# Low halves of the expert weights shared between VectorE and GpSimd

### What does this kernel compute?

```python
def _moe2_ref(x, w_gate, w_output_gate, w1, w2):     # x: 3072 x 512, w1: 8 x 512 x 1024, w2: 8 x 1024 x 512
    ...
    for e in range(E):
        mask = e_idx == e
        h = np.maximum(x[mask] @ w1[e], 0.0)
        ye = h @ w2[e]
        out[mask] = gate_w[mask, None] * eom[mask, e, None] * ye
```

### What does the change do?

From expert 1 on, GpSimd makes the low halves of pieces 4 to 7, and VectorE those of pieces 0 to 3. GpSimd counts its pieces on a semaphore of its own, on which TensorE and ScalarE wait for them; it makes all four ahead of the store of the first tile's results. The first pair of experts is taken out of the loop over pairs, on all engines.

```diff
+        def wait_lo(eng, e, q):
+            if isinstance(e, int) and e == 0:
+                eng.wait_ge(we_lo, q + 1)
+            elif q < KC:
+                eng.wait_ge(we_lo, SPLITS + KC * (e - 1) + q + 1)
+            else:
+                eng.wait_ge(we_lo_pool, (SPLITS - KC) * (e - 1) + q - KC + 1)
...
-            with eng.Fori(0, E // 2 - 1) as ep:
+            pair(0)
+            with eng.Fori(1, E // 2 - 1) as ep:
                 pair(ep)
             pair(E // 2 - 1)
...
+            def weights_lo(e, par, q):        # GpSimd
+                pool.wait_ge(we_hi, SPLITS * e + q + 1)
+                c = PIECE * q
+                pool.tensor_tensor(wset[par][:, 1, c:c + PIECE], stage[:, c:c + PIECE], wset[par][:, 0, c:c + PIECE],
+                                   ALU.subtract).then_inc(we_lo_pool, 1)
+
+            def expert(e, par):
                 n, first = expert_table(pool, e)
+                if not (isinstance(e, int) and e == E - 1):
+                    for q in range(KC, SPLITS):
+                        weights_lo(e + 1, 1 - par, q)
                 with pool.Fori(0, n) as i:
+                    store_y(first + i)
...
             def load_weights(e, pieces):      # ScalarE
                 for q in pieces:
-                    act.wait_ge(we_lo, SPLITS * (e - 1) + q + 1)
+                    wait_lo(act, e - 1, q)
                     c = slice(PIECE * q, PIECE * (q + 1))
                     act.dma_start(stage[:, c], w_exp[bass.ds(e, 1), :, c]...).then_inc(we_in[q], 16)
...
                 pieces(0, 1)                  # VectorE
                 hidden_lo(s, 0)
-                pieces(2, 3, 4)
+                pieces(2, 3)
                 hidden_lo(s, 1)
                 slot_lo(s + 1)
-                pieces(5, 6, 7)
                 rows_y(s)
```

More of the change, by code:

```diff
@@ L297, in build @@
         we_first = sem("we_first")
+        we_lo_pool = sem("we_lo_pool")
         xg_in = sem("xg_in")
@@ L564, in _, with store_y @@
                 pad(pool, e, pad_out)
-            with pool.Fori(0, E) as e:
+            def weights_lo(e, par, q):
[4 more added lines that the diff above has]
+            def expert(e, par):
                 n, first = expert_table(pool, e)
+                if not (isinstance(e, int) and e == E - 1):
+                    for q in range(KC, SPLITS):
+                        weights_lo(e + 1, 1 - par, q)
                 with pool.Fori(0, n) as i:
[L568 to L574, removed]
+                    store_y(first + i)
+            def store_y(s):
+                pool.wait_ge(idx_ready, s + 1)
+                pool.sem_inc(alone_pool, 1)
+                pool.indirect_dma_start(
+                    out=out[:, :], out_offset=bass.IndirectOffsetOnAxis(ap=out_idx[:, 0:1], axis=0),
+                    in_=yrow[:, :], in_offset=None, bounds_check=N - 1, oob_is_err=False).then_inc(y_stored, 16)
+                pool.wait_ge(y_stored, s * 16 + 16)
+                pool.sem_inc(yrow_free, 1)
+            expert(0, 0)
+            expert(1, 1)
+            with pool.Fori(1, E // 2 - 1) as ep:
+                expert(2 * ep, 0)
+                expert(2 * ep + 1, 1)
+            expert(E - 2, 0)
+            expert(E - 1, 1)
         @block.tensor
@@ L828, in expert_up @@
                         if first and half == 0:
-                            pe.wait_ge(we_lo, SPLITS * e + c + 1)
+                            wait_lo(pe, e, c)
                         for a, b in PASSES:
@@ L849, in expert_down @@
                         if first and c % 2 == 0:
-                            pe.wait_ge(we_lo, SPLITS * e + KC + c // 2 + 1)
+                            wait_lo(pe, e, KC + c // 2)
                         if c % 4 == 0:
```

### What does the profiler show before the change?

How to read it: one execution, slowest core, us unless ns; L and a number is a source line. 1 busy time by engine, 2 the same in 40 slices (tenths; PEclk the granted TensorE clock), 3 DMA queues, 4 the chain that set the end, 5 groups by cost and what they waited for, 6 DMA issues and landing times.

```text
span 1202.4 us, 18753 instructions
## 1 busy us (share of the span) xinstructions
PE 1101.2 (92%) x5816; PEld 948.6 (79%) x5817; DVE 735.3 (61%) x1828; ACT 539.3 (45%) x1207; POOL 229.8 (19%) x352
## 2 busy tenths in 40 slices
PE   3569999999989999999999999967989999899996
PEld 3458888988978988988988989955867778677875
DVE  5678987787776787787787762354464322734221
ACT  4456655555445455455455442244454222634221
POOL 2332222232222132131231220041000000000000
PEclk9989999999999999999999999987989999999998
DMA  5323421131131221221121103028272311631110
GB/s 168 100 87 123 157 69 46 56 96 42 60 94 44 61 83 54 61 76 60 56 80 60 41 31 140 1 105 294 97 276 93 134 44 38 218 129 35 44 41 20
DMA packets 40751, 105.56 MB, mean 88 GB/s; under 512 B 5662, under 2 KB 13854, under 8 KB 40672
## 3 DMA queue, kind: packets, MB, share of 16 engines
q1 hardware_dynamic: 26016, 53.95, 14.6%
q10 hardware_dynamic: 9936, 36.18, 8.9%
q0 software_dynamic: 4720, 14.46, 3.1%
HBM read 89.85 MB, written 15.76 MB: 88 GB/s over the span
## 4 chain that ended last, share of the span: by engine, by line
PE 73%; DVE 13%; issue 5%; ACT 5%; POOL 1%; DMA 1%; ACTq 1%; DVEq 0%; POOLq 0%; SPq 0%
PE triple L664 18%; PE triple L650 17%; PE triple L831 13%; PE double L854 12%; PE double L590 3%; PE triple L841 3%; PE triple L622 2%; PE double L679 1%; DVE kl L1135 1%; DVE xsum L1223 1%; PE triple L611 1%; PE triple L820 1%; DVE rmax L1168 1%; DVE double L1162 1%; ACT x2row L958 1%
## 5 line engine op out<-in xcount | busy, mean ns | idle before, releaser
L650 PE MATMUL triple<-xthi,wset 128*128 128x384 f32 x1024 | 290.8, 344 | 7.3 <-DVE xtlo L1227 4.3
L664 PE MATMUL triple<-wset,h2hi 128*128 128x512 f32 x768 | 248.4, 404 | 6.8 <-ACT x2row L958 6.6
L650 PEld LDWEIGHTS triple<-xthi,wset 128*128 128x128 f32 x1024 | 189.4, 190 | 14.7 <-DVE xtlo L1227 7.6
L854 PE MATMUL double<-wset,eht 128*128 128x512 f32 x672 | 176.6, 404 | 0.2
L831 PE MATMUL triple<-wset,ext 128*128 128x512 f32 x672 | 173.9, 409 | 1.6 <-DVE ext L1454 1.6
L650 PE MATMUL triple<-xtlo,wset 128*128 128x384 f32 x512 | 173.5, 339 | 0.0
L664 PEld LDWEIGHTS triple<-wset,h2hi 128*128 128x128 f32 x768 | 136.3, 188 | 31.4 <-ACT x2row L958 5.0
L831 PEld LDWEIGHTS triple<-wset,ext 128*128 128x128 f32 x672 | 128.6, 195 | 30.6 <-issue 1.9
L664 PE MATMUL triple<-wset,h2lo 128*128 128x512 f32 x384 | 151.5, 395 | 0.0
L949 ACT ACTIVATE r<-triple 128x384 f32<-128x384 f32 x128 | 62.4, 488 | 197.9 <-PE triple L650 197.8
L854 PEld LDWEIGHTS double<-wset,eht 128*128 128x128 f32 x672 | 122.5, 190 | 27.4 <-issue 2.9
(11 more groups left out here) (171 smaller groups left out, 1688.0 us busy)
## 6 DMA issues: line engine op xcount, KB each, us to landing
raw_qk<-qk SPq DMA_DIRECT2D x64, 454.0 KB, 3.3
stage<-w_exp ACTq DMA_DIRECT2D x56, 512.0 KB, 5.5
raw_v<-v SPq DMA_DIRECT2D x64, 128.0 KB, 2.1
xg<-expert_rows SPq DMA_DIRECT2D x29, 257.0 KB, 2.7
mlp_stage<-w_mlp ACTq DMA_DIRECT2D x13, 512.0 KB, 3.7
stage<-w_exp SPq DMA_DIRECT2D x8, 512.0 KB, 6.4
raw_vs<-vs SPq DMA_DIRECT2D x8, 256.0 KB, 2.9
expert_rows<-pad_row POOLq DMA_DIRECT2D x7, 257.0 KB, 5.1
```

What stands on the lines that cost most here:

```text
L650: mm = pe.matmul(up[j % 2][:, 0:BT], w_in[:, a, j // 2, c, P * (j % 2):P * (j % 2) + P], xt[par][b][:, c, :], start=c == 0 and (a, b) == P ...
L664: mm = pe.matmul(acc[q][:, :], h2[a][:, j % 2, P * q:P * q + P], w_out[:, b, j, :], start=j == 0 and (a, b) == PASSES[0], stop=j == NJ - 1 ...
L854: mm = pe.matmul(yps[:, :], eht[a][:, P * c:P * c + P], w2[par][:, b, c, :], start=c == 0 and (a, b) == PASSES[0], stop=c == FC - 1 and (a ...
```

### How fast was the old version?

| | before |
|---|---|
| time, median of 3 runs | 1202.44 us (1200.33 to 1202.73) |
| profiled execution: time, span | 1204.03 us, 1202.4 us |
| PE busy | 1101.2 us (92%) |
| DVE busy | 735.3 us (61%) |
| ACT busy | 539.3 us (45%) |
| POOL busy | 229.8 us (19%) |
| low halves, L1413 on DVE, x62 | 73.4 us, 1221 ns each |
| high halves, L1046 on ACT, x64 | 65.3 us, 1054 ns each |

### What happened to the run time?

Run time went up by 2.1%.

| | before | after |
|---|---|---|
| time, median | 1202.59 us (1200.33 to 1204.78, 4 runs) | 1227.89 us (1227.14 to 1230.2, 4 runs) |
| ratio to before, 95% interval | | 1.0214 (1.0190 to 1.0237) |
| profiled execution: time, span | | 1227.14 us, 1225.5 us |
| PE busy | | 1106.3 us (90%) |
| DVE busy | | 718.1 us (59%) |

What follows compares the result with a forecast made beforehand. TensorE was taken to set the expert phase's pace, with in-order ScalarE right behind it. 1202.4 us plus 17 for the late ReLU and 6 for the clock made 1225 us, range 1217 to 1232.

Steps and rivals of the forecast that it cites:

- GpSimd's price: Low halves of pieces 4 to 7 in the expert phase: GpSimd needs 2.38 us a piece, against 1.22 on VectorE.
- The chain of pieces 5, 6 and 7: GpSimd makes these low halves one behind the other from 1050.72, 3 x 2.38 = 7.14 us, to 1057.86.
- The delay of the ReLU: ScalarE's last reload issue holds the following tile's ReLU 2.8 us and TensorE waits: six experts, 17 us.
- The clock: TensorE's matmuls run slower after the new waits: 4 experts x 1.5 = 6 us, maybe nothing or 10.
- VectorE's relief: Per expert, four 1.22 us pieces leave VectorE, unawaited by TensorE; without held ReLU at most 8.5 us gain, chance faster 0.03.

### Why was the prediction right?

**The main cause.** The slowdown of 25.3 us comes from ScalarE's being held in program order. It issues the reload of the staging buffer only when the low half of each piece is made, GpSimd ends the last one about 3 us later than VectorE did, the first ReLU of the next tile stands behind that issue, and TensorE waits for the ReLU: six times, 25.6 us in all, where before it was twice and 6.8 us. In the four of these tiles that had no such wait before, its clock falls behind it, which costs another 7 us. With those issues given to GpSimd instead of ScalarE, and GpSimd's pieces left as they were, the kernel took 1205.19 us (ratio to before 1.0020, interval 1.0010 to 1.0029). With GpSimd's pieces taken away and ScalarE held by a useless copy of 2.76 us in the same six places, it took 1221.64 us, 19.5 more than before. So the hold is nearly all of the loss, and enough for most of it. With two of the four pieces back on VectorE, and the last issue so less late, it took 1209.27 us.

**GpSimd's price, right.** The prediction took 2.38 us for a piece from two that GpSimd made for the first expert. The 28 that it now makes for the later experts averaged 2424 ns, against 1221 on VectorE:

```profile
L579 POOL TENSOR_TENSOR wset<-stage,wset 128x1024 fp32r<-128x1024 f32 x28 | 67.3, 2424 | 58.9 <-ACT wset L1077 58.9
```

The Trainium skill, GPSIMD Engine Reference, section Engine selection, says that GpSimd is about twice as slow on elementwise work with two inputs; the trace agrees, 1.99 times. The chain of pieces 5, 6 and 7 that the last issue waits for was put at 7.14 us and took 7.14 in expert 5.

**The delay of the ReLU, right.** Forecast was 2.8 us late in six experts, 17 us. In the second tiles of experts 0, 2, 3 and 5 TensorE's time grew by 19.84 us, of which 7.20 are longer matmuls (58.01 us busy, for 50.81 before) and 12.64 are waiting, 3.16 for each. The first tiles of experts 2 and 5, which stand behind an expert of one tile, grew by 5.51 us. There the wait for the ReLU, which was there before, rose from 3.75 to 6.40 and from 3.01 to 6.42 us, about 6 us together. So the six delays cost nearly 19 us, 3.1 for each. That ScalarE waits at the issue itself is read from the trace: its last issue ends 0.50 us behind GpSimd's last piece. The Trainium skill, DMA: Bandwidth & Descriptors, section Anatomy of one DMA — SWDGE (gpsimd) path, says that the transfer engines do not wait on semaphores and that the wait is the issuing sequencer's; the trace agrees by that 0.50 us.

**The clock, right, and a little small.** Forecast were 4 x 1.5 = 6 us, from one tile of the kernel before in which nine matmuls behind a wait of 3.01 us took 3.89 us instead of 2.34. Measured are 7.20 in the four second tiles: nine matmuls took 3.61, 4.19, 3.35 and 3.72 us, and some beside them were slow too. The granted clock of those tiles was 0.82 to 0.90 (it was 1.00 before), so that TensorE ran a part of each at the lower of its two levels, 1.2 instead of 2.4 GHz, behind waits of 3.1 to 3.25 us. With twelve extra matmuls in each of these waits the clock stayed at 1.00 in them, the nine matmuls took 2.34 us again, and the kernel took 1218.81 us, 9.1 less than the change; 7.05 of these are in the four tiles. That 6 us came so near is in part luck, since the price of a wait is not fixed: with ScalarE held by the copy, three waits of 2.3 us brought the clock of their tiles to 0.90, and a fourth, of 2.30 us, left it at 1.00.

**VectorE's relief, small as forecast.** The five first tiles without a held ReLU came out 1.02 us shorter, which I put down to the pieces that VectorE no longer makes in them; no run isolates it. In the others the held ReLU set the pace. The prediction said that TensorE did not wait for these pieces, and left this term out of the sum.

**The sum.** 17 us of waits and 6 of clock made 1225 us, 2.9 under the 1227.89 measured. In the traces the terms come to +19.84, +5.51 and -1.02, and the phase starts 1.1 us earlier, against a difference of 23.1 in the spans of the two traces. The 1.1 us lie ahead of the stretch in which the change acts, and are not explained. Nor are the 2.2 us by which the medians are further apart than the traces.

**What the prediction did not name.** It did not weigh that GpSimd and VectorE get in each other's way. In the kernel after, VectorE has no piece left to make while GpSimd makes its last three, and its pieces averaged 1220 ns, as before. What was held up are small copies, 20.4 us instead of 4.9 in all, for which TensorE did not wait. But the contention decides what becomes of such a change when it is taken back in part. With VectorE making all the pieces and GpSimd subtracting as often on a buffer that nobody reads, the kernel took 1227.16 us all the same. VectorE's pieces rose to 1673 ns on average, and the issues were held by VectorE's late pieces. With that spare work begun only behind VectorE's last piece, it took 1202.77 us (ratio to before 1.0008, interval 0.9997 to 1.0018). That also clears the later store and the pair of experts taken out of the loop.

### What carries over to other kernels?

Work moved to a slower engine is priced by what waits for its last piece, and an engine that issues transfers between its own work passes such a wait on to everything behind it in program order. Ask of every wait in a queue of instructions which unrelated instruction stands next in it; the remedy is to let the engine that makes the data issue the transfer that depends on it (1205.19 instead of 1227.89 us here), which still did not make the offload pay. Here a wait of 3.1 to 3.25 us of TensorE cost another 1.4 to 2.8 us at the lower clock behind it.

### What was not expected of the hardware?

VectorE's and GpSimd's subtractions of two operands in the buffer memory (SBUF) did not overlap but ran in turns. In the run in which GpSimd issues the loads that wait for its pieces, in expert 5's first tile, the timelines of GpSimd and VectorE show it:

```profile
1036.85 2.42 POOL L580 TENSOR_TENSOR wset<-stage,wset 128x1024 fp32r<-128x1024 f32 x1
...
1040.48 2.36 POOL L580 TENSOR_TENSOR wset<-stage,wset 128x1024 fp32r<-128x1024 f32 x1
...
1036.90 7.03 DVE L1455 TENSOR_TENSOR wset<-stage,wset 128x1024 fp32r<-128x1024 f32 x2 [1.27 <-ACT wset L1086]
1043.86 0.68 DVE L1504 TENSOR_TENSOR eht<-triple,eht 128x512 fp32r<-128x512 f32 x1
```

VectorE's two pieces took 7.03 us; 2.42 and 2.36 of GpSimd's and twice 1.22 of its own make 7.2. In the kernel after even a copy of 128 x 2 numbers took 4.35 us instead of 0.17, until GpSimd's last piece ended. It began while GpSimd was at the second of three pieces and so was kept out past the end of one of them as well; six other such copies took about 2.05 us each, until the piece that was running ended. VectorE's subtractions with one operand in the accumulator memory kept their 690 ns. The Trainium skill, SBUF — State Buffer, section SBUF: two separate sides, calls the pair of ports that the two engines share "an exclusive lock, not a bandwidth split", also for VectorE operations with two inputs there; these rows agree with it.
